# Attention chunks: VectorE scales queries and keys one chunk ahead, the numerator goes before the phases, and GpSimd's sine product gets another release

**Trace summary.** One profiled execution on the slowest core, in us unless ns is written; L12 is line 12 of the kernel. 1 busy time (PEld: TensorE's weight loads), 2 busy tenths in 40 slices (PEclk: granted clock), 3 DMA queues, 4 the chain that ended last, 5 costly groups with the idle time before them and its releaser, 6 DMA issues.

```text
span 973.4 us, 18188 instructions
## 1 busy us (share of the span) xinstructions
PE 940.4 (97%) x5904; PEld 838.1 (86%) x5905; DVE 433.7 (45%) x794; ACT 441.1 (45%) x742; POOL 510.2 (52%) x429
## 2 busy tenths in 40 slices
PE   6999999999789999999999999999999999999997
PEld 5778888888687989989989999999999999999997
DVE  6898898887845333343333422212222122222111
ACT  7999989996612222222222333333333333333322
POOL 4134676666456976867769822343342433423433
PEclk9999999999989999999999999999999999999999
DMA  4643454420244534335455520010010000000000
GB/s 135 193 140 89 146 200 117 139 83 26 98 132 146 180 116 152 113 110 165 118 166 169 130 58 17 9 41 17 9 49 17 33 17 17 33 1 1 33 1 32
DMA packets 74122, 83.89 MB, mean 86 GB/s; under 512 B 57652, under 2 KB 63304, under 8 KB 71496
## 3 DMA queue, kind: packets, MB, share of 16 engines
q1 hardware_dynamic: 67048, 47.20, 17.5%
q0 software_dynamic: 6144, 34.65, 10.1%
q10 hardware_dynamic: 864, 1.19, 0.3%
HBM read 65.59 MB, written 17.38 MB: 85 GB/s over the span
## 4 chain that ended last, share of the span: by engine, by line
PE 85%; ACT 5%; DVE 4%; issue 3%; another core or an unknown queue 1%; POOL 1%; DMA 0%; POOLq 0%; DVEq 0%; ACTq 0%
PE bank L2189 21%; PE bank L2202 20%; PE bank L2152 12%; PE bank L2177 12%; PE bank L1139 3%; PE bank L2162 3%; PE bank L1198 2%; PE bank L1156 2%; PE bank L1184 2%; PE bank L1158 2%; PE bank L1116 1%; PE bank L1126 1%; PE bank L1189 1%; PE bank L1211 1%; DVE turn L886 1%
## 5 line engine op out<-in xcount | busy, mean ns | idle before, releaser
L1943 POOL TENSOR_TENSOR act_r<-act_f,act_r 128x512 fp32r<-128x512 f32 x96 | 124.5, 1297 | 258.4 <-ACT act_r L2005 258.3
L2202 PE MATMUL bank<-w_out_r,act_r 128*128 128x384 f32 x1152 | 216.5, 336 | 0.3 <-POOL act_r L1943 0.3
L2189 PE MATMUL bank<-x,w_in_r 128*128 128x512 f32 x864 | 215.7, 394 | 0.0
L2202 PEld LDWEIGHTS bank<-w_out_r,act_r 128*128 128x128 f32 x1152 | 203.8, 188 | 9.0 <-POOL act_r L1943 0.6
L2084 DVE TENSOR_TENSOR act_f<-bank,small 128x512 f32<-128x512 f32 x96 | 66.4, 692 | 286.9 <-ACT small L2002 269.5
L2189 PEld LDWEIGHTS bank<-x,w_in_r 128*128 128x128 f32 x864 | 160.6, 187 | 30.1
L2002 ACT ACTIVATE small<-bank 128x512 f32<-128x512 f32 x96 | 57.4, 598 | 194.8 <-PE bank L2189 194.7
L2152 PE MATMUL bank<-wm,x_tr 128*128 (+1 forms) x522 | 130.6, 404 | 0.8 <-issue 0.8
L2177 PE MATMUL bank<-wm,h_tr 128*128 (+1 forms) x696 | 125.6, 336 | 1.2 <-DVE h_tr L2061 1.2
L2177 PEld LDWEIGHTS bank<-wm,h_tr 128*128 128x128 f32 x696 | 121.4, 188 | 4.1 <-issue 1.7
L2152 PEld LDWEIGHTS bank<-wm,x_tr 128*128 128x128 f32 x522 | 97.1, 191 | 22.6 <-issue 1.1
(11 more groups left out here) (195 smaller groups left out, 1361.8 us busy)
## 6 DMA issues: line engine op xcount, KB each, us to landing
stage<-moe_w POOLq DMA_DIRECT2D x12, 1536.0 KB, 7.1
qkv_in<-in_qkv SPq DMA_DIRECT2D x24, 576.0 KB, 5.8
a_in<-in_a SPq DMA_DIRECT2D x11, 768.0 KB, 5.1
stage<-moe_w SPq DMA_DIRECT2D x4, 1536.0 KB
x_q<-x_sorted SPq DMA_DIRECT2D x116, 48.0 KB
y_sorted<-y_b SPq DMA_DIRECT2D x29, 192.0 KB
xg<-y_sorted SPq DMA_DIRECT2D x96, 48.0 KB, 1.9
stage<-w_out POOLq DMA_DIRECT2D x2, 1536.0 KB, 6.8
```

The source lines that it names most:

```text
L1943: pool.tensor_tensor(a[:, 1, :], act_f[f % 2][:, :], a[:, 0, :].bitcast(F32), ALU.subtract).then_inc(s_gl, 1)
L2189: last = pe.matmul(h_bank[f % 2][:, :], w_in_r[:, wp, t * F2 + f * P:t * F2 + (f + 1) * P], window_part(w, xp)[:, t, :], start=(t == 0 and ...
L2202: last = pe.matmul(o_bank[j][:, 0:W], a[:, ap, j * P:(j + 1) * P], w_out_r[:, wp, f * W:(f + 1) * W], start=(f == 0 and n == 0), stop=(f = ...
```

**Timings so far.**

| What | Value |
|---|---|
| time, median of 3 runs | 974.27 us |
| the profiled execution: time, span | 975.16 us, 973.4 us |
| busy over the span: PE, DVE, ACT, POOL | 97%, 45%, 45%, 52% |
| stretch 243.5 to 280 us (last chunks): PE busy | 27.97 of 36.5 us |

**Computes.**

```python
mag = np.sqrt(a_re**2 + a_im**2)
scale = np.minimum(mag, 0.999) / (mag + 1e-06)
a_re_n, a_im_n = a_re * scale, a_im * scale
for t in range(S):                      # B, H, S, D = 4, 8, 768, 48
    new_re = ar * S_re - ai * S_im      # ar, ai: step t of a_re_n, a_im_n
    new_im = ar * S_im + ai * S_re
    S_re, S_im = new_re + outer(k[t], v[t]), new_im
    y[t] = q[t] @ S_re
x = moe(y)                              # 3072 tokens, 384 wide, 8 experts, 1024 hidden
out = leaky_relu(x @ w_in, 0.01) @ w_out  # hidden width 2048
```

**Modification.**

`scale(m)` for chunks 3 and up leaves the place in front of `rotate(m)`, one iteration earlier: at the end of iteration m - 2, behind `phases` and `numerator` (odd) or behind `half_tangent` and in front of `pick_experts` (even). Chunks 1 and 2 stay where they were. In odd iterations `numerator` now stands in front of `phases`. `sine_eps(u)` on GpSimd waits for `s_nl` (signalled by `decay_log(u)`, the step behind the capping of the logarithm) in place of the scaling of a chunk. What is computed is the same.

```diff
--- before.py
+++ after.py
@@ -491,7 +491,7 @@
             pool.wait_ge(s_num, u + 1)
             pool.wait_ge(s_eps, u + 1)
             if u >= 3:
-                pool.wait_ge(s_qe, 2 * u - 4)
+                pool.wait_ge(s_nl, u + 1)
             pool.tensor_tensor(im, im, eps_mag[pair(u)][:, ucols(u)], ALU.mult).then_inc(s_sine_eps, 1)
 
         def carry_in(m):
@@ -1064,7 +1064,8 @@
                 turns(chain_angle(n))
             if n % B == 2 and B < n < NCH - 2:
                 positions(n // B - 1)
-            scale(n + 1)
+            if n < 2:
+                scale(n + 1)
             if n % 2 == 0:
                 rotate(n + 1)
                 mask(n, 1)
@@ -1077,6 +1078,8 @@
                 if n == 0:
                     for m in summed(n):
                         phases(m)
+                if n > 0:
+                    scale(n + 2)
                 if n % B == 0 and 0 < n < NCH:
                     pick_experts(n // B - 1)
                 if n == NCH - 2:
@@ -1088,10 +1091,11 @@
                 if u is not None:
                     left_half(u)
                     sum_squares(u)
+                if u is not None:
+                    numerator(u)
                 for m in summed(n):
                     phases(m)
-                if u is not None:
-                    numerator(u)
+                scale(n + 2)
             if n in (NCH - 3, NCH - 2):
                 first_trailing(n - NCH + 3)
             if n == NCH - 3:
```

**Estimate beforehand.** TensorE was taken to set the chunk loop's pace, waiting only for the rotated query. Ten pairs at 0.35 us (3.5 us) plus some 0.3 us in the last chunks made 3.8 us, hence 970.5 us, range 967.8 to 973.8 us.

**Outcome.** New time over old: 0.9977, so close to no change.

The changed kernel takes 972.88 us (median of 20 runs, 970.21 to 974.11) against 974.41 us for the kernel before (20 runs, 972.35 to 978.09). The ratio is 0.9977, with a 95% interval of 0.9969 to 0.9985: 2.2 us less (1.5 to 3.0 us), where 3.8 us had been forecast. The two medians by themselves lie 1.5 us apart and the two means 2.3 us; the document goes by the ratio. The profiled execution has a span of 969.7 us, at a mean TensorE clock of 0.994 as before.

A forecast was written before the change was run, and what follows sets the result against it.

The forecast's parts named there:

- the mechanism in the loop: Chunk loop: two 0.56 us products leave the path, rotation begins about 0.94 us earlier, TensorE's whole 0.34 us query wait goes.
- within 0.5%: Whole kernel: time within 0.5% of the kernel before, chance 0.68; faster by more 0.27, slower by more 0.05.
- where the displaced work goes: VectorE behind the half tangent: idle 0.66 us absorbs most, some 0.3 us spills into the next copies, covered by TensorE's work.
- the half tangent wait for the tanh: Half tangent on VectorE: will now wait for the tanh, ending at 164.97 us, so little of 0.94 us is won back.
- VectorE's idle time ahead of the state sum: Where a group is routed: idle 0.66 us ahead of the state takes up most of the two moved products.
- the cosine bound the earlier rotation: Odd iterations: the rotation's cosine half can't begin before 172.34 us; query ready near 173.3 us, 0.6 us ahead of before.
- The strongest way to slower: Scaling behind the half tangent delays output copy and second key 0.5 us or more in ten pairs, stalling TensorE: about 979.5 us.
- GpSimd's product starts about 1 us earlier and ends nothing: GpSimd's product: starts about 1 us earlier and ends nothing; no term for it in the sum.
- ten pairs at 0.35 us are 3.5 us: Chunk loop: TensorE's wait for the rotated query ends in each of ten pairs, 0.35 us each, 3.5 us together.
- the last chunks may give some 0.3 us: Last chunks, where TensorE is idle for 8.5 us: a gain of some 0.3 us, called an estimate.

**Why the prediction was right in direction and range, and high in its sum.**

The forecast was 970.5 us, 3.8 us under the kernel before, in a range of 967.8 to 973.8 us. The changed kernel took 972.9 us; the measured change is 2.2 us (ratio 0.9977, interval 0.9969 to 0.9985). The direction, the mechanism in the loop and "within 0.5%" hold. The sum was too high, and three of its steps missed. That it came no further off is in part luck, as the misses have both signs: 3.8 us, less 1.0 us in the first iteration, less 0.8 us in the pairs, and 0.6 us more in the last chunks, is the 2.6 to 2.7 us that the traces show up to the last scores.

**The main cause.** TensorE sets the pace in the loop and waited 0.25 to 0.40 us a pair of chunks for the rotated query. Taking two products of VectorE (0.94 us) out of the path to it ends that wait: 2.5 us in seven pairs from 100 to 243 us became none, and TensorE's scores, 0.99 us late at 85 us, are 1.73 us early at 239 us: 2.72 us won in seven and a half pairs. It needs both companions. With the scaling and the numerator moved and GpSimd's wait left as it was, the kernel took 978.6 us; with the scaling and the wait moved and the numerator left behind the phases, 1006.1 us; the numerator's move alone gave 975.2 us and GpSimd's new wait alone 986.3 us. All four are slower than the kernel before (974.2 to 974.4 us).

**Right: where the displaced work goes.** The prediction had the half tangent wait for the tanh (it does, 0.48 us), VectorE's idle time ahead of the state sum take the scaling up (it did: 0.66 us of idle became none), and the cosine bound the earlier rotation (it does, 0.34 us), with the query still there in time. The strongest way to slower, the output copy and the second key late enough to stall TensorE in each of ten pairs, did not come about in the changed kernel. With the numerator left behind the phases it did: TensorE waited 0.61 us for the second key in one pair and 2.19 us in the next.

**Missed: "GpSimd's product starts about 1 us earlier and ends nothing."** In the first iteration the scaling still stands in front of the rotation, and GpSimd's sine product no longer waits for it. It started at 39.00 us, VectorE's product at 39.21 us took 2.18 us in place of 0.56 us, and everything up to 85 us ran 1.0 us late. The prediction had put this term at nothing. With the old wait put back for that one unit, the product took 0.56 us and the loop came 0.8 us earlier, in a trace that had started 0.16 us later; the whole kernel took 971.7 us (ratio 0.9973), which by itself can't be told from 0.9977. In the loop the same product costs nothing because it now runs beside the rotation, whose operands lie half in PSUM: 0.55 us with GpSimd at work or not. The Trainium skill, "SBUF — State Buffer", section "Who interferes with whom", states the rule behind it: a VectorE instruction with two SBUF inputs and a GpSimd instruction that reads SBUF take turns whole. The traces agree: the three stretched instructions (2.18, 2.19 and 2.45 us) end 0.42, 0.43 and 0.81 us behind the end of the GpSimd instruction, and alone they take 0.56, 0.56 and 0.96 us.

**Missized: "ten pairs at 0.35 us are 3.5 us".** The rate held (0.36 us a pair), the count did not. The wait was there in all ten pairs of the kernel before, 3.4 us in all, but the change ended it in eight. In the first pair the scaling of chunk 2 keeps its place in front of the rotation, and TensorE still waits 0.30 us at 52 us (0.29 us before). In the second the scaling is out of the way, but VectorE then waits for the cosine, and TensorE still waits 0.22 us (0.29 us before):

```profile
70.59 0.56 DVE L925 TENSOR_TENSOR kr<-bank,cos 128x384 f32<-128x384 f32 x1 [0.78 <-ACT cos L699]
```

The prediction had named this bound of the cosine and had worked out for one later pair that it leaves time enough; in the second pair it doesn't. That makes 2.7 us in place of 3.5 us.

**Missized: "the last chunks may give some 0.3 us".** They gave 0.9 us: from 1.73 us ahead at 239 us TensorE goes to 271.60 - 268.94 = 2.66 us ahead at its last scores. It is no single wait. Near 255 us the wait for the query was 1.55 us and is 0.61 us, but the next one, for the transposed query, grew from 0.69 to 1.63 us and took that back. Before:

```profile
255.69 0.31 PE L1156 MATMUL bank<-ident,qr 128*96 128x128 f32 x1 [1.55 <-DVE qr L927]
258.47 1.13 PE L1139 MATMUL bank<-q_t,k_t 96*128 96x128 f32 x8 [0.69 <-ACT q_t L708]
```

After:

```profile
253.01 0.32 PE L1160 MATMUL bank<-ident,qr 128*96 128x128 f32 x1 [0.61 <-DVE qr L927]
256.73 1.13 PE L1143 MATMUL bank<-q_t,k_t 96*128 96x128 f32 x8 [1.63 <-ACT q_t L708]
```

Over all of TensorE's waits from 243 us to the last scores, 5.5 us became 4.6 us.

**The account.** Up to the last scores it is +0.99 (first iteration) - 2.72 (loop) - 0.93 (last chunks) = -2.66 us. Behind them the traces part by the granted clock. Each runs at half clock near 280 us and in one or two more stretches of about 4 us: the kernel before near 300 us, the changed kernel near 270 us, and in a second profile of the changed kernel near 259 and near 272 us. A stretch of 4 us costs about 1.6 us. The runs of one kernel scatter over 4 us, and the changed kernel's go from 970.2 us at a mean clock of 0.998 to 974.1 us at 0.991. The timed 2.2 us (1.5 to 3.0 us) agree with 2.66 us. How much of the 1.0 us of the first iteration reaches the whole time, the timings don't resolve.

**What to carry to other kernels.**

A wait on another engine's semaphore may be there to keep two instructions apart that share no data. Before such a wait is moved, look at what runs on VectorE and GpSimd beside each other at its new place, in the first and last iterations too, where the order differs. Count a per-iteration gain only over the iterations in which the change takes the work off the path, and in each of them look at what binds next; here two of ten pairs gave nothing, one because its work stayed in place and one because the cosine was late. And when an instruction is moved later, see what the other engine starts at that moment: 0.87 us of delay, which put a scaling product behind the start of a GpSimd instruction in every pair, cost this kernel 33 us against the changed one, where 3 had been expected.

**What the runs showed of the hardware that was not expected.**

- What VectorE loses to GpSimd depends on when it starts, not on how long it is: a cast of 4 elements a partition took 1.64 us (in place of 0.17 us) behind a GpSimd product that had begun 0.19 us earlier, a 384-column product 2.19 us in place of 0.56 us, a 768-column one 2.45 us in place of 0.96 us. Products with one operand in PSUM kept their 0.55 us beside the same GpSimd instruction.
- A loop that leaves TensorE idle for 1.6 and 2.2 us in turn of 24 us a pair can get the half clock in every pair: with the numerator behind the phases the mean granted clock of the whole program was 0.977 in place of 0.994, and about 1.6 us of the 3.7 us that a pair lost are cumulative sums that ran slower (1.49 and 2.36 us where the kernel before took 0.81 and 1.45 us).
- Two profiles of the same kernel agreed to 0.04 us from 43 to 256.7 us and then parted by 1.6 us (scores at 264.16 us in one, 265.80 us in the other): from 257.6 to 261.5 us one was granted half the clock and the other all of it.
